# One expert tile is routed from the first half of the tokens during attention, and its products run beside the sort of all tokens

## What was changed

The first 18 attention steps hold 2304 tokens, so that at least one of the 8 experts has 256 of them. During steps 22 to 33 VectorE routes these tokens alone: it picks the expert that most of them chose, and the first 256 of its tokens in this half (`pick_best` to `pick_tokens`), with three small groups of products on TensorE. SyncE loads that expert's `w1` and `w2` during attention, ahead of the store of zeros to `y_slot`, and GpSimd splits both, makes 12 of the 18 one-hot rows and gathers the 256 rows. That tile is transposed in the last attention step and is tile 0; its up products follow the last value products, with the count products of the sort in the middle of them. Its high down products come next, then the 36 permutation products of the sort, then its low down products, then 40 idle products instead of 80. In the sort the picked expert comes first (`e0_to_front`), so its remaining tiles follow; the number of tiles and all arithmetic stay. GpSimd's one-hot and gate constants are made earlier, some buffers change places, and the sort's gate sums and ranks move behind the permutation.

```diff
@@ -77,7 +77,11 @@
     NP = K_PARTS
     SCORE_SCALE = 1.0 / (POOL * D ** 0.5)
     LANES_POOL = 3
-    IDLE = (80, 20, 24)
+    IDLE = (40, 20, 24)
+    EARLY = 2 * J
+    PICK = 2 * J + LAG - 1
+    LANES_EARLY = 6
+    assert EARLY * P > E * (W - 1) and EARLY <= P
...
-        w1_hi = at("w1_hi", [P, KD, FF], X_AT, F32R)
-        w1_lo = at("w1_lo", [P, KD, FF], X_AT + WB, F32R)
-        w2_hi = at("w2_hi", [P, KF, DM], X_AT + 2 * WB, F32R)
-        w2_lo = at("w2_lo", [P, KF, DM], X_AT + 3 * WB, F32R)
+        w1_hi = at("w1_hi", [P, KD, FF], QS_AT, F32R)
+        w1_lo = at("w1_lo", [P, KD, FF], V_AT, F32R)
+        w2_hi = at("w2_hi", [P, KF, DM], QR_AT, F32R)
+        w2_lo = at("w2_lo", [P, KF, DM], QS1_AT, F32R)
...
+            eng.wait_ge(e0_ok, 1)
+            e = eng.value_load(e0_i[0:1, 0:1], min_val=0, max_val=E - 1)
+            eng.wait_ge(keys_ok, 2 * K_PARTS * PAIRS)
+            eng.dma_start(raw_up, w1_v[ds(e, 1)].squeeze(0)).then_inc(w1_in, 16)
+            eng.wait_ge(b0_full, k_turn[PAIRS - 1, NP - 1] + 1)
+            eng.wait_ge(v_kept, 16 * PAIRS)
+            for g, half_raw in enumerate((raw_down[:, 0:KF // 2, :], e_raw_late[:, :, :])):
+                eng.dma_start(half_raw, w2_v[ds(e, 1), :, g * KF // 2:(g + 1) * KF // 2, :].squeeze(0)).then_inc(e_w2_in, 16)
+            eng.sem_inc(w2_in, 16)
...
             eng.wait_ge(experts_ok, 2)
-            e = eng.value_load(expert_i[0:1, 0:1], min_val=0, max_val=E - 1)
-            eng.dma_start(raw_up, w1_v[ds(e, 1)].squeeze(0)).then_inc(w1_in, 16)
+            eng.wait_ge(raw_free[1], 1)
+            eng.wait_ge(perm_ok, 1)
             for h in range(2):
-                eng.wait_ge(half_in[h], 16)
-            eng.dma_start(raw_down, w2_v[ds(e, 1)].squeeze(0)).then_inc(w2_in, 16)
+                eng.wait_ge(half_in[h], 32)
+            for a in range(2):
+                eng.wait_ge(x_out[a], 16 * (PAIRS // 2 + 1))
+            wout_v = w_out.rearrange("(t p) f -> p t f", p=P)
             eng.dma_start(win_raw[:, :, :], w_in.rearrange("(t p) f -> p t f", p=P)).then_inc(w_in_in, 16)
-            for g in range(2):
...
+            eng.wait_ge(w1_in, 16)
+            eng.wait_ge(b0_full, q_turn[(PAIRS - 1) * J - 1] + 1)
+            for f in range(2):
+                half = slice(f * HALF, (f + 1) * HALF)
+                eng.tensor_copy(w1_hi[:, :, half], raw_up[:, :, half]).then_inc(w1_hi_ok[f], 1)
+            eng.wait_ge(e_lane_ok, 1)
+            for c in range(LANES_EARLY, EARLY):
+                eng.tensor_scalar(e_lane_hot[:, c, :], iota_l[:, :], e_lane[:, c:c + 1], None, ALU.is_equal).then_inc(e_hots_ok, 1)
+            for f in range(2):
+                half = slice(f * HALF, (f + 1) * HALF)
+                eng.wait_ge(w1_hi_ok[f], 1)
+                eng.tensor_tensor(w1_lo[:, :, half], raw_up[:, :, half], w1_hi[:, :, half].bitcast(F32), ALU.subtract)\
+                   .then_inc(w1_lo_ok[f], 1)
+            eng.wait_ge(w1_lo_ok[1], 1)
+            eng.sem_inc(raw_free[0], 1)
+
+            eng.wait_ge(e_perm_ok, 1)
+            eng.wait_ge(v_copied, PAIRS)
+            eng.wait_ge(vT_full, 2 * PAIRS)
+            for a in range(2):
+                eng.wait_ge(x_out[a], 32)
+            for h in range(2):
+                eng.sem_inc(gather_go, 1)
+                eng.indirect_dma_start(out=x_rows[h][:, :], out_offset=None, in_=x_tok[0:EARLY * P, :],
+                                       in_offset=bass.IndirectOffsetOnAxis(ap=perm_e[:, h:h + 1], axis=0)).then_inc(half_in[h], 16)
+                eng.sem_inc(idx_ok[0], 1)
+
+            eng.wait_ge(e_w2_in, 32)
+            halves = [(g, slice(g * KF // 2, (g + 1) * KF // 2), x) for g, x in enumerate((raw_down[:, 0:KF // 2, :], e_raw_late[:, :, :]))]
+            for g, half, half_raw in halves:
+                eng.tensor_copy(w2_hi[:, half, :], half_raw).then_inc(w2_hi_ok[g], 1)
+            eng.wait_ge(b0_full, q_turn[STEPS - 1] + 1)
+            for g, half, half_raw in halves:
+                eng.wait_ge(w2_hi_ok[g], 1)
+                eng.tensor_tensor(w2_lo[:, half, :], half_raw, w2_hi[:, half, :].bitcast(F32), ALU.subtract).then_inc(w2_lo_ok[g], 1)
+            eng.wait_ge(w2_lo_ok[1], 1)
+            eng.sem_inc(raw_free[1], 1)
 
...
                 eng.indirect_dma_start(out=x_rows[h][:, :], out_offset=None, in_=x_tok,
-                                       in_offset=bass.IndirectOffsetOnAxis(ap=perm_u[:, h:h + 1], axis=0)).then_inc(half_in[h], 16)
+                                       in_offset=bass.IndirectOffsetOnAxis(ap=perm_u[:, 2 + h:3 + h], axis=0)).then_inc(half_in[h], 16)
...
+            def early_totals():
+
+                eng.wait_ge(consts_ok, 3)
+                eng.wait_ge(e_asked, 1)
+                eng.matmul(e_total_bank, all_one[:, :], e_count, start=True, stop=True).then_inc(e_summed, 1)
+
+            def early_ranks():
+
+                eng.wait_ge(e_asked, 2)
+                eng.matmul(e_before_bank, before[:, :], e_sel, start=True, stop=True)
+                eng.matmul(e_column_bank, all_one[:, :], e_sel, start=True, stop=True).then_inc(e_summed, 1)
+
+            def early_places():
+
+                eng.wait_ge(vw_ok, 2 * PAIRS)
+                eng.wait_ge(e_hots_ok, 2 + EARLY)
+                for c in range(EARLY):
+                    last = eng.matmul(e_sums_bank, e_lane_hot[:, c, :], e_col_hot[:, c, :, :].rearrange("p n t -> p (n t)"),
+                                      start=(c == 0), stop=(c == EARLY - 1))
+                last.then_inc(e_summed, 1)
 
             eng.wait_ge(zeros_ok, 4)
...
+                if n == STEPS - 1:
+                    tile_transposed(0)
...
+                if n == PICK + 2:
+                    early_totals()
+                if n == PICK + 4:
+                    early_ranks()
+                if n == STEPS - 4:
+                    early_places()
...
+            def expert_counts():
+
+                eng.wait_ge(onehot_ok, 1)
+                eng.matmul(bank0[:, 0:E * BLK], before[:, :], onehot, start=True, stop=True)
+                eng.matmul(total, all_one[:, :], onehot, start=True, stop=True).then_inc(counts_ok, 1)
+
...
+                    if not later(t) and f < 2 * 2 and f % 2 == 0:
+                        eng.wait_ge(pT_read[g], STEPS)
+                    if not later(t) and f == KF // 2:
+                        expert_counts()
+                        eng.wait_ge(norm_done, STEPS - 1)
...
+            def down_hi(h):
+
+                half = slice(h * P, (h + 1) * P)
+                for c in range(KF):
+                    if h == 0 and c % (KF // 2) == 0:
+                        eng.wait_ge(w2_lo_ok[c // (KF // 2)], 1)
+                    if h == 0 and c % 2 == 0:
+                        eng.wait_ge(relu_hi_ok[c // 2], 1)
+                    eng.matmul(y_bank[h], reluT_hi[:, c, half], w2_hi[:, c, :], start=(c == 0), stop=False)
+                    eng.matmul(y_bank[h], reluT_hi[:, c, half], w2_lo[:, c, :], start=False, stop=False)
+
+            def down_lo(h):
+
+                half = slice(h * P, (h + 1) * P)
+                for c in range(KF):
+                    if h == 0 and c % 2 == 0:
+                        eng.wait_ge(relu_lo_ok[c // 2], 1)
+                    last = eng.matmul(y_bank[h], reluT_lo[:, c, half], w2_hi[:, c, :], start=False, stop=(c == KF - 1))
+                last.then_inc(y_done[h], 1)
+
             def expert_tile(t):
...
+            up_tile(0)
+            eng.wait_ge(norm_done, STEPS)
+            for h in range(2):
+                eng.wait_ge(y_ok[h], 1)
+                down_hi(h)
+            slot_tokens()
+            for h in range(2):
+                down_lo(h)
             keep_busy(IDLE[0])
             eng.wait_ge(perm_ok, 1)
             keep_busy(IDLE[0])
             eng.wait_ge(perm_ok, 1)
-            tile_transposed(0, IDLE[1:])
-            up_tile(0)
-            tile_transposed(1)
-            expert_tile(1)
+            tile_transposed(1, IDLE[1:])
+            up_tile(1)
+            tile_transposed(2)
...
-            eng.wait_ge(y_zeroed, 16)
-            for a in range(2):
-                eng.wait_ge(x_out[a], 16 * (PAIRS // 2 + 1))
-            cut_up_hi(0, 1)
...
+            def pick_best():
+
+                eng.wait_ge(consts_ok, 9)
+                eng.wait_ge(bias_ok, 1)
+                eng.wait_ge(q_ok, 2 + PAIRS - 1)
+                eng.wait_ge(lg_ok, EARLY)
+                link(eng.tensor_tensor(e_logits, logits[:, 0:EARLY, :], bias_1[:, 0:EARLY, :], ALU.add))
+                link(eng.tensor_reduce(e_top, e_logits, X, ALU.max))
+                link(eng.tensor_tensor(e_logits, e_logits, e_top.unsqueeze(2).broadcast_to([P, EARLY, E]), ALU.subtract))
...
+            def pick_onehot():
+
+                link(eng.scalar_tensor_tensor(out=e_cand, in0=e_logits, scalar=0.0, in1=iota_e[:, :].unsqueeze(1).broadcast_to([P, EARLY, E]),
...
+            def pick_expert():
+
```

(210 more changed lines are left out.)

297 lines of the change are left out of this document (184 added, 113 removed).

## The computation

```python
# attention: q, k, v are (8, 8, 576, 64); keys and values are means over 8 positions
k_p = k.reshape(B, H, Sp, pool, D).mean(axis=3)
v_p = v.reshape(B, H, Sp, pool, D).mean(axis=3)
scores = scale * np.matmul(q, k_p.transpose(0, 1, 3, 2))
attn = softmax(scores)
x = np.matmul(attn, v_p)            # then laid out as (4608, 512)
# mixture of experts: w_gate (512, 8), w1 (8, 512, 1024), w2 (8, 1024, 512)
logits = x @ w_gate + modality_bias[modality_id]
e_idx = np.argmax(logits, axis=1)
for e in range(E):
    mask = e_idx == e
    h = np.maximum(x[mask] @ w1[e], 0.0)
    out[mask] = gate_w[mask, None] * (h @ w2[e])
# dense layer: w_in (512, 1024), w_out (1024, 512)
h = x @ w_in
solu = h * softmax(h)
ln = (solu - mu) / np.sqrt(var + 1e-06) * g_ln
out = ln @ w_out
```

## Baseline

| what | value |
|---|---|
| time, median of 3 | 1104.77 us (1104.47 to 1106.96) |
| the profiled execution | 1106.53 us, span 1104.6 us |
| TensorE busy | 1059.6 us (96%) |
| VectorE busy | 553.0 us (50%) |
| ScalarE busy | 379.6 us (34%) |
| GpSimd busy | 294.4 us (27%) |
| chain that ended last | TensorE 91%, VectorE 5%, issue 2%, ScalarE 1%, DMA 1% |

### Profiler output for the unedited kernel

How to read it: one execution, slowest core, us unless ns; L and a number is a source line. 1 busy time by engine, 2 the same in 40 slices (tenths; PEclk the granted TensorE clock), 3 DMA queues, 4 the chain that set the end, 5 groups by cost and what they waited for, 6 DMA issues and landing times.

```text
span 1104.6 us, 20734 instructions
## 1 busy us (share of the span) xinstructions
PE 1059.6 (96%) x7552; PEld 925.4 (84%) x7552; DVE 553.0 (50%) x1394; ACT 379.6 (34%) x608; POOL 294.4 (27%) x348
## 2 busy tenths in 40 slices
PE   5999993999999999999999989999999999999998
PEld 4788882899999999999999978888888888888886
DVE  6577778621142211112411136676667766776665
ACT  3766641311141211122411213433343333433342
POOL 2787402264446510001101001211112121212110
PEclk8999996899999999999999999999999999999999
DMA  8877515661133111211111011111111111111110
GB/s 282 341 282 279 208 58 226 223 248 55 45 117 115 43 53 47 50 38 38 57 47 58 19 40 38 38 47 38 47 38 47 38 47 38 42 43 38 47 39 29
DMA packets 45834, 100.15 MB, mean 91 GB/s; under 512 B 15584, under 2 KB 18656, under 8 KB 45280
## 3 DMA queue, kind: packets, MB, share of 16 engines
q1 hardware_dynamic: 24832, 51.17, 12.6%
q0 software_dynamic: 9728, 28.39, 8.3%
q10 hardware_dynamic: 11232, 20.01, 4.9%
HBM read 65.80 MB, written 33.76 MB: 90 GB/s over the span
## 4 chain that ended last, share of the span: by engine, by line
PE 91%; DVE 5%; issue 2%; ACT 1%; DMA 1%; SPq 0%; POOL 0%; POOLq 0%; ACTq 0%; DVEq 0%
PE bank L996 7%; PE bank L998 7%; PE bank L997 7%; PE bank L1083 6%; PE bank L1013 6%; PE bank L1012 6%; PE bank L1017 6%; PE bank L1088 6%; PE bank L1084 6%; PE bank L1064 6%; PE bank L1060 6%; PE bank L1059 6%; PE bank L893 4%; PE bank L866 3%; PE bank L1074 3%; PE bank L876 2%
## 5 line engine op out<-in xcount | busy, mean ns | idle before, releaser
L1565 DVE SCALAR_TENSOR_TENSOR reluT_lo<-bank,reluT_hi 128x512 fp32r<-128x512 f32 x76 | 51.9, 691 | 311.8 <-ACT reluT_hi L1254 310.0
L996 PE MATMUL bank<-xT_hi,w_hi 128*128 128x256 f32 x608 | 172.1, 283 | 1.4 <-DVE xT_lo L1558 1.4
L998 PE MATMUL bank<-xT_hi,w_lo 128*128 128x256 f32 x608 | 172.1, 283 | 0.0
L997 PE MATMUL bank<-xT_lo,w_hi 128*128 128x256 f32 x608 | 172.1, 283 | 0.0
L1012 PE MATMUL bank<-w_hi,reluT_hi 128*128 128x512 f32 x304 | 120.2, 395 | 0.0
L996 PEld LDWEIGHTS bank<-xT_hi,w_hi 128*128 128x128 f32 x608 | 116.6, 192 | 2.3 <-issue 1.6
L1013 PE MATMUL bank<-w_lo,reluT_hi 128*128 128x512 f32 x304 | 118.5, 390 | 0.0
L997 PEld LDWEIGHTS bank<-xT_lo,w_hi 128*128 128x128 f32 x608 | 116.6, 192 | 0.7
L998 PEld LDWEIGHTS bank<-xT_hi,w_lo 128*128 128x128 f32 x608 | 116.7, 192 | 0.0
L1083 PE MATMUL bank<-wout_hi,hidT_hi 128*128 128x512 f32 x288 | 115.5, 401 | 1.0 <-ACT hidT_hi L1336 1.0
L1084 PE MATMUL bank<-wout_lo,hidT_hi 128*128 128x512 f32 x288 | 112.6, 391 | 0.0
(11 more groups left out here) (207 smaller groups left out, 1991.0 us busy)
## 6 DMA issues: line engine op xcount, KB each, us to landing
raw<-in_moe_w_dram SPq DMA_DIRECT2D x6, 2048.0 KB, 9.4
y_slot<-y_res ACTq DMA_DIRECT2D x38, 256.0 KB, 2.0
k_raw<-in_k_dram SPq DMA_DIRECT2D x12, 768.0 KB, 9.5
v_raw<-in_v_dram SPq DMA_DIRECT2D x12, 768.0 KB, 11.6
x_tok<-x_pair ACTq DMA_DIRECT2D x4, 2304.0 KB, 7.9
q_raw<-in_q_dram SPq DMA_DIRECT2D x6, 1152.0 KB, 10.2
y_slot<-zero_row SPq DMA_DIRECT2D x1, 3584.0 KB, 18.8
q_raw<-in_q_dram SPq DMA_DIRECT2D x6, 384.0 KB, 10.3
```

What stands on the lines that cost most here:

```text
L996: eng.matmul(hT_bank[g][:, f % 2, :], w1_hi[:, c, chunk], xT_hi[:, c, :], start=(c == 0), stop=False)
L997: eng.matmul(hT_bank[g][:, f % 2, :], w1_hi[:, c, chunk], xT_lo[:, c, :], start=False, stop=False)
L998: last = eng.matmul(hT_bank[g][:, f % 2, :], w1_lo[:, c, chunk], xT_hi[:, c, :], start=False, stop=(c == KD - 1))
```

## Timing with the edit

The edit cost 0.86% of the run time.

The kernel became slower: 1114.48 us, median of 5 (1113.99 to 1114.71), against 1104.77 us, median of 5 (1101.89 to 1108.85). The ratio is 1.0086, with a 95% interval from 1.0067 to 1.0105. The profiled execution took 1114.71 us, with a span of 1113.0 us.

The account below looks back on a forecast made before the run. The prediction took a chain through the sort and tile 0's gather, transposition and splitting as the bound where the change acts, with TensorE full behind it. Sum: 1104.8 - 23.5 + 5.5 = 1086.8 us; predicted 1087 us, range 1081 to 1095 us.

Parts of the forecast that it names:

- Step 1: Behind the sort: one tile's up products, transposes and down products, 23.5 us, leave the stretch and run while VectorE sorts.
- Step 2: In attention: some 45 short VectorE operations, about 9 us in 9.1 us idle, lose 3 us; splitting tile 0 loses 1.5 us.
- splitting tile 0: In attention: splitting this tile ahead of the last normalisations was charged 1.5 us.
- Step 3: In the sort: it ends later by 1 us for count products between up products and under 1 us for four more links.
- four links: In the sort: four more links were charged under 1 us.
- Step 4: Behind the permutation: relu_lo, low down products and 84 idle products keep the next tile about as far behind perm_u as tile 0 was.
- The rival to the other side: GpSimd splits both matrices; loads landing 20 us late delay count products and sort: about 1109 us; slower had chance 0.04.

## Review

### Why the prediction was wrong

The prediction was 1087 us, 1081 to 1095, faster with a chance of 0.93; the kernel took 1114.5 us and was slower than the 1104.8 us of before.

**The main cause.** GpSimd splits the expert's weights while attention runs, and each of its large operations stops the VectorE operations of a certain kind that meet it; VectorE feeds TensorE there, so TensorE idles and comes back at half its clock. Three one-hot rows of 0.25 us each took 9.2 us under two subtractions on GpSimd. With a single wait added, so that GpSimd subtracts only after the rows, the kernel took 1104.2 us instead of 1114.5: 10.2 us, more than the whole 9.7 us by which the change had lost. With GpSimd's copy moved as well, and the tile's tokens chosen one attention step earlier, it took 1095.3 us, 0.9914 of the time before.

**Which VectorE operations are stopped.** In the traces these were: `TENSOR_SCALAR` operations and a conversion from buffer to buffer, a copy (3.67 us for 0.68 already in the kernel before, under GpSimd's sums for the pooling), and additions and subtractions of two tensors in the buffer. Operations that read an accumulator bank, the reductions and the small reciprocals kept their time under the same GpSimd operations. The Trainium skill, in "SBUF — State Buffer", section "Who interferes with whom", says that VectorE in a mode that uses both ports, or with two inputs from the buffer while GpSimd reads it, shares a port pair with GpSimd, and that the one that comes second blocks fully until the first is done. This case's trace agrees: 4.59 us for a row of 0.25 us, as long as one GpSimd subtraction (about 4.5 us), and VectorE's three rows ended at 162.54 us, 0.2 us after GpSimd's two subtractions.

**Step 1: one tile of 23.5 us leaves the stretch behind the sort.** Right. From the first up product behind the sort to the end the kernel ran 896.4 us before and 872.6 us after, 23.8 us less.

**Step 2: attention loses 3 us to some 45 short VectorE operations, and 1.5 us for splitting tile 0.** This is the step that failed. Between attention step 23, the last one ahead of the added operations, and the end of attention 29.2 us were lost. The sum counted VectorE's idle time (9.1 us in that stretch) and the nominal 0.2 us of each operation, and did not ask what GpSimd would be doing at that moment. GpSimd's 9.05 us for one low part was in the prediction, but only as something that might end late, not as something that stops VectorE. With the subtractions and the copy on GpSimd moved and the tokens chosen a step earlier, 8.4 us are still lost, about 4 us more than the 4.5 us charged. Part of these is the same cause again: in that variant the first three added operations moved their step by 2.4 us, and of these an addition and a subtraction of 144 elements took 0.82 and 1.12 us under GpSimd's sums for the pooling, though one of 288 elements took 0.46 us beside an idle GpSimd. What the added chains cost by their own length is therefore not shown. Of the two terms, the one for splitting tile 0 was too small in the kernel after, where the end of the last attention step, counted from the subtraction of its row maxima, took 4.2 us more than before against 1.5 us charged, with late rows of tile 0 among the causes; with the tokens chosen a step earlier and the copy moved it took 0.9 us more.

**The clock.** The prediction charged nothing for it. After a wait of 6.96 us the same 16 products took 2.19 us instead of 1.15, and the mean granted clock was 0.85 and 0.70 in the two stretches from 118 to 173 us, against 1.00 before. A wait can therefore be paid more than once, but not every wait was: in the kernel after, a wait of 1.33 us was followed by 16 products in 2.19 us, and one of 2.67 us by 16 products in 1.20 us. When GpSimd's copy was moved off two operations of VectorE, TensorE's wait fell from 3.97 to 1.04 us and the products behind it from 2.19 to 1.20 us; the kernel gained 3.1 us.

**Step 3: the sort ends later by 1 us for the count products and under 1 us for four links.** Mis-sized. From the last value products to `perm_u` it took 25.1 us before and 28.4 us after, 3.2 us more; of these 2.7 us are the sort's first addition, which met GpSimd's last subtraction (3.19 us for 0.46). Without it the sort ended 0.5 us later, less than the 1 to 2 us charged. The prediction's sum also left the four links out: 3, 1.5, 1 and up to 1 us make 5.5 to 6.5 us, and it took 5.5.

**Step 4: from perm_u to the next tile it takes about as long as before.** Mis-sized by 2.9 us: 9.5 us before, 12.4 us after. The low down products start only when their inputs are made behind `perm_u`, at 228.60 us, and take 5.44 us for what is 3.6 us at 0.23 us a product; the 40 idle products of 2.41 us follow, and the rows of the next tile are transposed behind both.

**The rival to the other side.** The prediction named GpSimd's splits of the weights as the way to a slower kernel, with about 1109 us, but through late loads and a late tile 0. Late rows did hold the last attention step, with waits of 0.55 and 0.90 us and products behind them that took 1.91 us for 1.07; choosing the tokens a step earlier was worth 5.9 us together with the sort's first addition. TensorE never waited for the low parts of the weights. The rival's chance of 0.04 was far too small: the way in which work on an engine off the path can hurt was looked for in its end time alone.

The sum over the profile: 29.2 us in attention, less the head start of 3.1 us, 3.2 us in the sort and 2.9 us behind it are 32.2 us, against 23.8 us gained: 8.4 us slower, which is 1113.0 - 1104.6 us.

What stays open: how much of the 8.4 us is the own length of the added chains, and why the variant in which GpSimd makes all one-hot rows spread from 1101.7 to 1117.5 us.

### What to carry to other kernels

Before bulk work is put on an idle GpSimd, list the VectorE operations that will run beside it and mark those that go from buffer to buffer: each of them can cost the rest of a GpSimd operation, however small it is itself. A trace taken before the change can show this: in the sort of the kernel before, one one-hot row of 33 took 3.26 us where the median was 0.24. If such work must run there, hold it behind a semaphore until those VectorE operations are through, and let it lie over operations that read accumulator banks; here one wait gave back 10.2 us. Added links are costed by where in a step the next product waits for them, not by the engine's idle share, and a wait of TensorE is costed with the slower products behind it.

### What was not expected of the hardware

- A conversion of 18 elements per partition took 1.81 us instead of 0.18, and a one-hot row of 128 elements 4.59 us instead of 0.25: the delay follows the GpSimd operation, not the size of the one that waits.
- The blocked time on the path was paid back with a surplus: moving GpSimd's subtractions off three rows that stood still for 8.6 us gave 10.2 us; moving its copy off two operations, with 2.1 us won on VectorE in all, gave 3.1 us.
- GpSimd's copy, done in two halves, held two VectorE operations in turn: a conversion took 1.49 us and the operation behind it 1.80 us, for 0.18 each.
- The subtractions on GpSimd kept their time (8.97 us over the blocked rows, 9.07 us over VectorE's reads of accumulator banks).
